# Coarse scores one slot earlier, the values' loads ahead of the raw loads, and the last block and the last store in halves

## The edit

The second coarse scores of a unit are issued in slot 4 instead of 5. In SyncE's loop a slot's window loads for "AV" are issued before its raw loads instead of after them. The last block of hidden features in the second layer goes through relu, square, cast and subtraction in two halves of its 256 tokens, with the square on VectorE instead of GpSimd. The last block of 128 tokens is multiplied with its gate and stored in two halves of its features.

```diff
--- before.py
+++ after.py
@@ -71,7 +71,7 @@
 
     SLOTS = 2 * NF1
     LEAD = 24
-    LATER = [(2, "Sd", 0), (5, "Sd", 1),
+    LATER = [(2, "Sd", 0), (4, "Sd", 1),
              (7, "PdT", 0), (8, "S", 0), (10, "PdT", 1), (12, "S", 2), (13, "OD", 0),
              (14, "PT", 0), (16, "AV", 0), (17, "PT", 1), (19, "PT", 2), (21, "AV", 1), (24, "M", 0)]
 
@@ -505,6 +505,15 @@
         def sigmoid_parts(c, f):
             return [(t, half) for t, slots in enumerate(gate_slots(c)) for half in range(2) if slots[1 + half] == f]
 
+
+        M_END = NC * NF2 - 1
+
+        def pieces(c, f):
+            n = tiles[c][1]
+            if c * NF2 + f < M_END:
+                return [(0, slice(0, n))]
+            return [(t, slice(t * P, (t + 1) * P)) for t in range(n // P)]
+
         EARLY = {5: 0, 7: 1, 9: 2, 11: 3}
 
         def units_by(c):
@@ -624,13 +633,13 @@
             for slot in range(-LEAD, SLOTS * NU):
                 if slot in V_LOAD:
                     load_v_sum(*V_LOAD[slot])
-                for x_ in flips_at(slot):
-                    if HALF <= flip_of[x_] < len(flips) - RAW:
-                        load_later(flip_of[x_] + RAW)
                 for kind, u, n in steps_at(slot):
                     for part in parts_of(kind, u, n):
                         if kind == "AV" and NW_U * u + part + 2 < NWIN:
                             load_window(NW_U * u + part + 2)
+                for x_ in flips_at(slot):
+                    if HALF <= flip_of[x_] < len(flips) - RAW:
+                        load_later(flip_of[x_] + RAW)
                 for kind, u, _ in steps_at(slot - ROOT_OUT):
                     if kind == "V":
                         store_rstd(u)
@@ -664,10 +673,14 @@
                 if c + 2 < NC:
                     load_shifted(c + 2)
                 for t in range(n // P):
-                    sp.wait_ge(out_ready, block_of(c, t) + 1)
-                    sp.dma_start(out[g0 + t * P:g0 + (t + 1) * P, :], gate[:, t, :]).then_inc(out_stored[t], 16)
+                    halves = 2 if block_of(c, t) + 1 == T // P else 1
+                    for half in range(halves):
+                        at = slice(half * (E // halves), (half + 1) * (E // halves))
+                        sp.wait_ge(out_ready, block_of(c, t) + half + 1)
+                        sp.dma_start(out[g0 + t * P:g0 + (t + 1) * P, at], gate[:, t, at]).then_inc(out_stored[t], 16)
             for t in range(CHUNKS):
-                sp.wait_ge(out_stored[t], 16 * sum(t < n // P for _, n in tiles))
+                last = 16 if t + 1 == tiles[-1][1] // P else 0
+                sp.wait_ge(out_stored[t], 16 * sum(t < n // P for _, n in tiles) + last)
 
         @block.gpsimd
         def _(pool):
@@ -789,6 +802,8 @@
                 n = tiles[c][1]
                 for f in range(NF2):
                     m = c * NF2 + f
+                    if m == M_END:
+                        break
                     pool.wait_ge(k_relu, m + 1)
                     r = relu_k[:, m % 2, 0:n]
                     nc.gpsimd.tensor_tensor(r, r, r, ALU.mult).then_inc(k_square, 1)
@@ -1014,6 +1029,8 @@
                     pe.wait_ge(w_split, lo_index["wv", f // 4, f] + 1)
                 ws, hs = (wv_hi, wv_lo), (kh_hi, kh_lo)
                 for t in range(tiles[c][1] // P):
+                    if m == M_END:
+                        pe.wait_ge(k_split, m + t + 1)
                     if f == 0:
                         if c == 0:
                             pe.wait_ge(y_used, KT * (NU - 1) + t + 1)
@@ -1233,15 +1250,17 @@
                 act.wait_ge(k_ready, m + 1)
                 if m >= 2:
                     act.wait_ge(k_split, m - 1)
-                nc.scalar.activation(relu_k[:, m % 2, 0:n], psH[:, m % 2, 0:n], ACT.Relu).then_inc(k_relu, 1)
+                for _, at in pieces(c, f):
+                    nc.scalar.activation(relu_k[:, m % 2, at], psH[:, m % 2, at], ACT.Relu).then_inc(k_relu, 1)
 
             def hi_k(c, f):
                 n = tiles[c][1]
                 m = c * NF2 + f
-                act.wait_ge(k_square, m + 1)
                 if m >= 2:
                     act.wait_ge(k_used, m - 1)
-                copy(kh_hi[:, m % 2, 0:n], relu_k[:, m % 2, 0:n]).then_inc(k_hi_ready, 1)
+                for i, at in pieces(c, f):
+                    act.wait_ge(k_square, m + i + 1)
+                    copy(kh_hi[:, m % 2, at], relu_k[:, m % 2, at]).then_inc(k_hi_ready, 1)
 
             turn_o("Tk", 0)
             turn_o("Tq", 0)
@@ -1585,9 +1604,16 @@
             def lo_k(c, f):
                 n = tiles[c][1]
                 m = c * NF2 + f
-                dve.wait_ge(k_hi_ready, m + 1)
-                nc.vector.tensor_tensor(kh_lo[:, m % 2, 0:n], relu_k[:, m % 2, 0:n], kh_hi[:, m % 2, 0:n].bitcast(F32),
-                                        ALU.subtract).then_inc(k_split, 1)
+                if m == M_END:
+                    dve.wait_ge(k_square, m)
+                    for i, at in pieces(c, f):
+                        r = relu_k[:, m % 2, at]
+                        dve.wait_ge(k_relu, m + i + 1)
+                        nc.vector.tensor_tensor(r, r, r, ALU.mult).then_inc(k_square, 1)
+                for i, at in pieces(c, f):
+                    dve.wait_ge(k_hi_ready, m + i + 1)
+                    nc.vector.tensor_tensor(kh_lo[:, m % 2, at], relu_k[:, m % 2, at], kh_hi[:, m % 2, at].bitcast(F32),
+                                            ALU.subtract).then_inc(k_split, 1)
 
             scale_y(NU - 1, (0, 1))
             lo_k(0, 0)
@@ -1608,7 +1634,13 @@
                         dve.wait_ge(v_ready, block_of(c, t) - c + 1)
                     else:
                         dve.wait_ge(k_used, NF2 * (c + 1))
-                    nc.vector.tensor_tensor(gate[:, t, :], gate[:, t, :], psY[:, t, :], ALU.mult).then_inc(out_ready, 1)
+                    if block_of(c, t) + 1 < T // P:
+                        nc.vector.tensor_tensor(gate[:, t, :], gate[:, t, :], psY[:, t, :], ALU.mult).then_inc(out_ready, 1)
+                        continue
+
+                    for half in range(2):
+                        at = slice(half * (E // 2), (half + 1) * (E // 2))
+                        nc.vector.tensor_tensor(gate[:, t, at], gate[:, t, at], psY[:, t, at], ALU.mult).then_inc(out_ready, 1)
 
 
 # ---- launch: one core; inputs and outputs as the reference has them ----
```

## What the kernel has to compute

```python
def sm_attn(qq, kk, vv):                         # coarse attention, on means of 4 tokens
    s = scale * qq @ kk.T;  a = softmax(s);  return a @ vv
q_d, k_d, v_d = (z.reshape(B, H, S // 4, 4, D).mean(axis=3) for z in (q, k, v))
out_up = np.repeat(sm_attn(q_d, k_d, v_d), 4, axis=2)
mask = abs(pos[:, None] - pos[None, :]) < 4      # local attention, 7 keys for each query
out_local = softmax(where(mask, scale * q @ k.T, -1e9)) @ v
x = heads_to_features(out_up + out_local)        # (4, 576, 512)

# first layer: d_ff 2048
xn = (x - mean(x)) / sqrt(var(x) + 1e-6) * g_ln
x = x + relu(xn @ w_ch1) @ w_ch2

# second layer: d_ff 1024
x_prev = x shifted by one token (zero at the start of a sequence)
xk = mu_k * x + (1 - mu_k) * x_prev
xr = mu_r * x + (1 - mu_r) * x_prev
k = relu(xk @ w_k)
out = sigmoid(xr @ w_r) * (k * k @ w_v)
```

## The kernel as it stood

| what | value |
| --- | --- |
| time, median of 3 runs | 782.68 us (781.73 to 785.26) |
| profiled execution, its own time | 782.57 us |
| profiled execution, span | 780.7 us |
| granted clock of TensorE, mean | 0.999 |
| PE busy | 755.7 us (97%) |
| DVE busy | 433.0 us (55%) |
| ACT busy | 269.5 us (35%) |
| POOL busy | 225.2 us (29%) |
| `out_dram<-gate` stores | 18 of 256 KB, median 2.2 us from issue to landing |
| `v_win<-in_v_dram` loads | 84 of 56 KB |
| `raw` loads of q and k | 208 of 36 KB, median 2.1 and 1.9 us from issue to landing |

### Profiler output for the unedited kernel

How to read it: one execution, slowest core, us unless ns; L and a number is a source line. 1 busy time by engine, 2 the same in 40 slices (tenths; PEclk the granted TensorE clock), 3 DMA queues, 4 the chain that set the end, 5 groups by cost and what they waited for, 6 DMA issues and landing times.

```text
span 780.7 us, 15717 instructions
## 1 busy us (share of the span) xinstructions
PE 755.7 (97%) x6412; PEld 693.8 (89%) x6412; DVE 433.0 (55%) x797; ACT 269.5 (35%) x640; POOL 225.2 (29%) x260
## 2 busy tenths in 40 slices
PE   5799999999999999999999999999999999999997
PEld 5589999999999999989999999998888888888886
DVE  5967654434654344553443433466687576766655
ACT  5655422223123223223222321455433434423322
POOL 5266654133343224434312313003111111111101
PEclk9999999999999999999999999999999999999999
DMA  9982441220441022252011001731103002010010
GB/s 193 235 271 45 95 90 29 51 64 7 81 94 39 13 55 55 46 96 57 10 29 39 2 14 34 274 109 35 51 1 108 1 9 72 1 55 1 0 55 28
DMA packets 117959, 49.67 MB, mean 64 GB/s; under 512 B 96640, under 2 KB 106880, under 8 KB 117888
## 3 DMA queue, kind: packets, MB, share of 16 engines
q1 hardware_dynamic: 117888, 48.68, 24.9%
HBM read 39.20 MB, written 9.45 MB: 62 GB/s over the span
## 4 chain that ended last, share of the span: by engine, by line
PE 90%; SPq 3%; ACT 2%; issue 2%; DVE 2%; DMA 1%; POOL 0%; POOLq 0%; DVEq 0%; ACTq 0%
PE psH L955 26%; PE psY L972 23%; PE psH L1006 12%; PE psY L1025 12%; PE psA L988 6%; SPq L533 2%; PE psA L872 2%; PE psA L903 2%; PE psA L820 1%; ACT prob L1099 1%; PE psA L848 1%; PE psA L833 1%; PE psA L883 1%; DMA v_win<-in_v_dram 1%; DMA k_first<-in_k_dram 0%
## 5 line engine op out<-in xcount | busy, mean ns | idle before, releaser
L1565 DVE SCALAR_TENSOR_TENSOR h_lo<-psH,h_hi 128x288 fp32r<-128x288 f32 x128 | 58.4, 456 | 202.3 <-ACT h_hi L1273 202.3
L972 PE MATMUL psY<-h_hi,w_hi 128*128 128x288 f32 x512 | 158.5, 310 | 0.1
L955 PE MATMUL psH<-xc_hi,w_hi 128*128 128x288 f32 x512 | 156.1, 305 | 2.4 <-DVE xc_lo L1437 2.4
L955 PE MATMUL psH<-xc_lo,w_hi 128*128 128x288 f32 x512 | 152.2, 297 | 0.0
L955 PE MATMUL psH<-xc_hi,w_lo 128*128 128x288 f32 x512 | 151.8, 297 | 0.0
L972 PE MATMUL psY<-h_hi,w_lo 128*128 128x288 f32 x512 | 150.9, 295 | 0.0
L972 PE MATMUL psY<-h_lo,w_hi 128*128 128x288 f32 x512 | 150.9, 295 | 0.0
L1273 ACT ACTIVATE h_hi<-psH 128x288 fp32r<-128x288 f32 x128 | 52.5, 410 | 258.2 <-PE psH L955 258.1
L794 POOL TENSOR_TENSOR relu_k<-relu_k 128x512 f32<-128x512 f32 (+1 forms) x40 | 39.0, 975 | 246.9 <-ACT relu_k L1236 246.9
L955 PEld LDWEIGHTS psH<-xc_hi,w_hi 128*128 128x128 f32 x512 | 97.1, 190 | 5.5 <-issue 4.6
L972 PEld LDWEIGHTS psY<-h_hi,w_hi 128*128 128x128 f32 x512 | 96.1, 188 | 3.7 <-issue 1.3
(11 more groups left out here) (169 smaller groups left out, 1333.4 us busy)
## 6 DMA issues: line engine op xcount, KB each, us to landing
w_raw<-in_moe_w_ch_dram SPq DMA_DIRECT2D x8, 1024.0 KB, 7.4
v_win<-in_v_dram SPq DMA_DIRECT2D x84, 56.0 KB
x_scratch<-x SPq DMA_DIRECT2D x8, 576.0 KB, 4.0
out_dram<-gate SPq DMA_DIRECT2D x18, 256.0 KB, 2.2
raw<-in_q_dram SPq DMA_DIRECT2D x112, 36.0 KB, 2.1
raw<-in_k_dram SPq DMA_DIRECT2D x96, 36.0 KB, 1.9
v_raw<-in_v_dram SPq DMA_DIRECT2D x12, 288.0 KB
x_sh<-x_scratch SPq DMA_DIRECT2D x3, 1026.0 KB, 5.5
```

Source lines behind the costliest of these rows:

```text
L955: ins = mm(psH[:, m % 2, 0:N], ws[a][:, kt, f * P:(f + 1) * P], xx[bb][:, kt], start=(kt == 0 and i == 0), stop=(kt == KT - 1 and i == 2))
L972: ins = mm(psY[:, d, 0:N], ws[a][:, f, d * P:(d + 1) * P], hs[bb][:, m % 2], start=(f == 0 and i == 0), stop=(f == NF1 - 1 and i == 2))
L1565: nc.vector.scalar_tensor_tensor(out=h_lo[:, m % 2], in0=psH[:, m % 2, 0:N], scalar=0.0, in1=h_hi[:, m % 2].bitcast(F32), op0=ALU.max, op1 ...
```

## Measured

Run time went down by 0.92%.

The changed kernel takes 776.29 us (median of 4 runs, 775.92 to 777.15). The kernel before took 783.8 us over the 4 runs beside it. The ratio is 0.9908, 95% interval 0.988 to 0.9936, that is 5.0 to 9.4 us less. In a second series the ratio was 0.9898 (0.9881 to 0.9915). The profiled execution took 776.42 us with a span of 774.6 us, against 780.7 us before; TensorE is busy 754.5 us (97%) of it.

What follows compares the result with a forecast made beforehand. TensorE, busy 97% of the 780.7 us span, was taken as the bound, so only idle gaps could be won: 2.1 + 2.5 + 0.6 = 5.2 us, from 782.7 to 777.5 us, range 774.8 to 780.6.

Steps and rivals of the forecast that it cites:

- The coarse scores: Second coarse scores a slot earlier: 4.2 us of waits before the transposes go, about 2.1 come back; net gain 2.1 us.
- The first unit: Coarse scores there: the 1.6 us gap goes without a new wait, since weight casts delay both exponentials alike.
- The windows: Values' four transfers issued before raw loads land about 4 us earlier; both TensorE waits go, gain 2.5 us.
- The tail: Last block halved, its square on VectorE: nearly all of the 0.7 us wait goes; gain 0.6 us.
- the store by halves: Last store: brings little, since each store's issue, about 0.5 us on the same queue, eats the shorter transfer.
- The way to the other side: Flips late by up to 2.2 us twice, 0.8 us waits in six units: about 784 us; slower by over 0.5%: 0.03.

## Review

### Why the prediction was right, and which terms were off

**The main cause.** TensorE is busy 97% of the span, and the change takes waits out of the rest: seven waits for the exponentials of the second coarse scores (4.2 us), two waits for a window of values (2.5 us) and one before the last block (0.7 us) went, and new waits of 1.6 us came. With the scores' slot alone the kernel was 3.7 us faster (ratio 0.9952, 0.9936 to 0.9968), with the loads' order alone 2.8 us (0.9964, 0.9953 to 0.9976), with the last block's halves alone 0.9 us, which is not clear of no change (0.9991, 0.998 to 1.0002), and with the last store's halves alone not faster (1.0008, 0.9996 to 1.0019). Forecast were 777.5 us and 5.2 us less; measured were 776.29 us and 7.5 us less by the medians, 6.1 us less in the two spans.

**The coarse scores: mechanism right, net gain too small.** The attention runs in units of 288 tokens, seven of them under the first layer. The forecast was 2.1 us net: 4.2 gone, 2.1 new, since the second scores wait for the PSUM pair until the first exponentials have read it. The new waits came at that place, six of them, none in the first unit. Five are 0.2 us in the rows, where the sum had 0.3 to 0.4. The sixth, in the second unit, is 0.7 us. There VectorE took up the first scores' maxima 2.28 us after the scores had begun, in the third unit 1.61 us after. It was late because it had stood still 1.40 us for a raw load of q, as the timeline of the changed kernel shows:

```profile
100.60 0.78 DVE L1364 STREAM_TRANSPOSE qT<-raw 128x576 f32<-128x576 f32 x1 [1.40 <-DMA raw<-in_q_dram]
...
105.05 0.71 PE L835 MATMUL psA<-kdT,qdT 64*72 64x144 f32 x8
...
107.33 0.74 DVE L1378 TENSOR_REDUCE top_d<-psA 72x4 f32<-72x576 f32 x1
...
109.99 0.71 PE L835 MATMUL psA<-kdT,qdT 64*72 64x144 f32 x8 [0.65 <-ACT prob L1116]
...
167.48 0.71 PE L835 MATMUL psA<-kdT,qdT 64*72 64x144 f32 x8
...
169.09 0.74 DVE L1378 TENSOR_REDUCE top_d<-psA 72x4 f32<-72x576 f32 x1
```

The two go together from trace to trace: with a wait for the load of 0.81, 1.20, 1.40 and 1.49 us the maxima come 1.68, 2.08, 2.28 and 2.37 us after the scores. With the scores' slot alone changed the load's wait was the 0.81, and the new wait of the unit was 0.26 us instead of 0.65. The load's wait is there in the kernel before too (1.20 us), and 1.49 us with SyncE's old order in one kernel, so it is not the new order alone that makes it long; what does stays open. One sampled unit could not show this.

The sum took the old waits, 4.2 us, from the rows at face value, and this is the term that was mis-sized. By the pace of ScalarE's step on each block of the first layer, a wait costs more than the idle time in its row (the last section has the numbers): 1.72 us in the first unit and 0.60 in each of the five others that can be read alone; with as much in the second unit it is 5.3 in all. The new waits cost by the same measure 0.25 us in five units and about 0.7 in the second, 2.0 in all, close to the 2.1 of the forecast. Net the scores gave 3.4 us by pace, 1.3 more than forecast. Issued a slot earlier still, the scores waited 12.0 us in seven places and the kernel was 9.9 us slower than before; all these waits end with the exponentials that read the PSUM pair.

**The first unit: right outcome, wrong reason.** The forecast had no new wait there, since the weight casts on ScalarE would delay both exponentials alike. They delay only the second. In the kernel before, the first start at 48.54 us, right after their maxima are ready (48.51), and end at 50.08, 0.6 us before TensorE comes to the new place (50.74 in the changed kernel, whose trace is 0.07 us later there). The second had their maxima at 54.88 and stood behind a block's relu and two weight casts until 56.22:

```profile
48.54 0.38 ACT L1099 ACTIVATE prob<-psA,bias_d 72x144 f32<-72x144 f32 x1 [0.27 <-DVE bias_d L1362]
...
54.79 0.41 ACT L1273 ACTIVATE h_hi<-psH 128x288 fp32r<-128x288 f32 x1 [2.48 <-PE psH L955]
55.10 0.72 ACT L1164 ACTIVATE w_hi<-w_raw,params 128x512 fp32r<-128x512 f32 x1
55.72 0.61 ACT L1178 CAST w_hi<-w_raw 128x512 fp32r<-128x512 f32 x1
56.22 0.38 ACT L1099 ACTIVATE prob<-psA,bias_d 72x144 f32<-72x144 f32 x1
```

In the changed kernel the second start at 52.65, ahead of that relu (54.87). The long gap went because the exponentials got in front of this work, and no new one came because the first were done in time.

**The windows: right.** The forecast was 2.5 us, with landing 4 us earlier and no harm from the later raw loads. Both waits went, by pace 0.99 + 1.68 = 2.7 us, and alone the edit gave 2.8 us. The raw loads start 1.8 us later for it, where 2.2 was forecast, and at the places of the old window waits they still come in time for the step that needs them, VectorE's transpose. With them issued one slot later the kernel took 776.02 us, but that moved them by only 0.6 us where the queue was full; four slots later cost 13 us (789.3 us), with 13.7 us of waits of VectorE for them.

**The tail: right in kind, a little too large.** Forecast 0.6 us; from the last relu to the end it is 0.46 us less, with the block's halves alone 0.53 less and with the store's halves alone 0.14 more. A wait of 0.2 us is left: the halves go through four engine steps one after the other (relu, square, cast, subtraction, about 0.3 us each), and TensorE begins the block's products 1.53 us after the relu began, where it was 2.03 with the whole block. That the store by halves brings little was right; it brings nothing: from the end of the last product to the end of the span it is 2.53 us with halves and 2.51 us before. The reason given, that the issue of each store on the one queue eats what the shorter transfer saves, is what the queue shows with the store's halves alone, at smaller sizes than the 0.5 us named: the second half is issued 0.12 us after its data are ready, behind the first half's issue of 0.38 us, where the whole store goes after 0.03 us, and it lands 1.9 us after its issue instead of 2.0. The Trainium skill, in "DMA: Bandwidth & Descriptors", section "Anatomy of one DMA — SWDGE (gpsimd) path", says of transfers issued by GpSimd that most of their fixed cost is the confirmation that the last byte has landed. This store is issued by SyncE, and the traces do not show the confirmation; that half the bytes saved only about 0.1 of 2.0 us agrees with a cost that is mostly fixed.

**The way to the other side did not come.** It asked for waits of 0.8 us at the second coarse scores in six units, and late flips. One new wait reached 0.7, and of VectorE's transposes of raw loads one waited for its load, 1.4 us in the changed kernel and 1.2 before.

### What to carry to other kernels

A step that is moved earlier inherits the wait of the step before it on the same buffer: look up, in every unit and not in one, when that buffer is read out. When both places wait, it is the order of work on the engine that reads out that can be changed: with the exponentials issued ahead of the next relu, nearly all of the wait went. Left were 0.3 us of the 4.2 us in the old slot and the 1.6 us in the new one. TensorE did not wait for the relu that started later for it. In a queue that issues transfers in program order, put first what is needed first. Measure the room of what is pushed back by pushing it further, and read from the trace by how much it really moved: where the queue is full, the place in the program does not set the time.

### What the runs showed of the hardware

A TensorE wait costs more than its row says. Here are ScalarE's `h_hi` steps around the coarse scores of the fourth unit, in the kernel before, in the changed kernel, and in the one with the exponentials ahead of the relu:

```profile
236.12 0.41 ACT L1273 ACTIVATE h_hi<-psH 128x288 fp32r<-128x288 f32 x1
...
244.48 0.41 ACT L1273 ACTIVATE h_hi<-psH 128x288 fp32r<-128x288 f32 x1 [0.99 <-PE psH L955]
```

```profile
233.42 0.41 ACT L1292 ACTIVATE h_hi<-psH 128x288 fp32r<-128x288 f32 x1
...
241.43 0.41 ACT L1292 ACTIVATE h_hi<-psH 128x288 fp32r<-128x288 f32 x1 [1.00 <-PE psH L970]
```

```profile
233.96 0.41 ACT L1292 ACTIVATE h_hi<-psH 128x288 fp32r<-128x288 f32 x1
...
241.72 0.41 ACT L1292 ACTIVATE h_hi<-psH 128x288 fp32r<-128x288 f32 x1 [1.00 <-PE psH L970]
```

The two blocks take 8.36, 8.01 and 7.76 us for the same matmuls. With no wait it is 7.76; a wait whose row says about 0.44 us costs 0.60, and one of about 0.19 us costs 0.25. The gap of 1.55 us in the first unit cost 1.72. In the rows the matmuls of 0.29 us start 0.13 us apart, so each row ends 0.16 us after the next one could begin, and the idle time in a row is counted from that end. That fits the 0.16 and 0.17 us missing in front of the transposes; in front of the scores only 0.06 are missing, and why is open. The Trainium skill, in "Perfetto Trace Analysis", section "Tensor Engine Instruction (MATMUL, LD_WEIGHTS)", says likewise that a matmul's reported end is estimated from its size and not observed. To price a wait on TensorE, compare the pace of a recurring step on another engine.
